# Attention and expert kernel: row maxima of the last 64 queries taken from a 128-row tile, and loads, holds, sums and maxima placed differently

**Profiler page.** One profiled execution on the slowest core, in us unless ns is written; L12 is line 12 of the kernel. 1 busy time (PEld: TensorE's weight loads), 2 busy tenths in 40 slices (PEclk: granted clock), 3 DMA queues, 4 the chain that ended last, 5 costly groups with the idle time before them and its releaser, 6 DMA issues.

```text
span 1177.7 us, 19244 instructions
## 1 busy us (share of the span) xinstructions
PE 1059.6 (90%) x6683; PEld 855.5 (73%) x6684; DVE 538.7 (46%) x969; ACT 351.1 (30%) x581; POOL 272.2 (23%) x163
## 2 busy tenths in 40 slices
PE   7998978788887879989998997899999999999998
PEld 3665645555555658768877875699998999989997
DVE  5566555465354445462254245444343434434332
ACT  3333224223312132351152244332222223222222
POOL 1334245245225233260043025500000000000000
PEclk9898978978887999999999998799999999999999
DMA  3121231123113385271155134401000000000000
GB/s 85 53 64 50 67 105 51 50 72 113 60 28 82 108 298 177 90 267 53 36 166 190 50 111 162 141 1 28 28 27 27 27 20 6 27 27 1 28 1 27
DMA packets 43080, 88.41 MB, mean 75 GB/s; under 512 B 13968, under 2 KB 13968, under 8 KB 43024
## 3 DMA queue, kind: packets, MB, share of 16 engines
q1 hardware_dynamic: 33216, 65.35, 17.3%
q10 hardware_dynamic: 6768, 12.32, 3.2%
q0 software_dynamic: 3040, 9.96, 3.1%
HBM read 67.68 MB, written 19.94 MB: 74 GB/s over the span
## 4 chain that ended last, share of the span: by engine, by line
PE 67%; issue 15%; DVE 6%; POOL 4%; DMA 4%; ACT 2%; ACTq 1%; SPq 1%; DVEq 0%; POOLq 0%
PE ps L920 17%; PE ps L933 17%; PE ps L872 5%; PE ps L554 4%; POOL wparts L435 3%; PE ps L849 3%; PE ps L649 2%; DMA stage<-weights 2%; PE ps L625 2%; PE ps L524 2%; PE ps L638 2%; DVE negmax L1257 2%; PE ps L562 2%; PE ps L512 1%; PE ps L714 1%
## 5 line engine op out<-in xcount | busy, mean ns | idle before, releaser
L920 PE MATMUL ps<-th,wparts 128*128 128x384 f32 x768 | 198.3, 339 | 4.5 <-ACT orow L1175 3.0
L933 PE MATMUL ps<-wparts,gh 128*128 128x512 f32 x576 | 179.5, 393 | 0.0
L920 PEld LDWEIGHTS ps<-th,wparts 128*128 128x128 f32 x768 | 142.1, 190 | 12.8 <-issue 3.9
L920 PE MATMUL ps<-tl,wparts 128*128 128x384 f32 x384 | 130.3, 339 | 0.0
L849 PE MATMUL ps<-wparts,xh 128*128 x368 | 116.9, 399 | 12.8 <-DVE xl L1452 9.6
L435 POOL TENSOR_TENSOR wparts<-stage,wparts 128x1024 fp32r<-128x1024 f32 x32 | 89.0, 2794 | 156.1 <-ACT wparts L983 155.9
L872 PE MATMUL ps<-wparts,hh 128*128 x352 | 113.4, 404 | 10.1 <-issue 3.9
L933 PEld LDWEIGHTS ps<-wparts,gh 128*128 128x128 f32 x576 | 106.7, 188 | 18.2
L933 PE MATMUL ps<-wparts,gl 128*128 128x512 f32 x288 | 113.8, 395 | 0.0
L1538 DVE TENSOR_SCALAR act_g<-act_g 128x384 f32<-128x384 f32 x96 | 34.5, 359 | 168.6 <-ACT act_g L1164 168.6
L1164 ACT ACTIVATE act_g<-ps 128x384 f32<-128x384 f32 x96 | 47.2, 492 | 179.9 <-PE ps L920 179.3
(11 more groups left out here) (216 smaller groups left out, 1712.1 us busy)
## 6 DMA issues: line engine op xcount, KB each, us to landing
stage<-weights SPq DMA_DIRECT2D x52, 512.0 KB, 4.4
stage_first<-weights SPq DMA_DIRECT2D x28, 512.0 KB, 5.1
xs<-x_sorted ACTq DMA_DIRECT2D x24, 256.0 KB, 2.7
y_slots<-yrow ACTq DMA_DIRECT2D x23, 256.0 KB, 2.1
kraw<-kT SPq DMA_DIRECT2D x16, 288.0 KB, 2.8
qraw<-qT SPq DMA_DIRECT2D x16, 288.0 KB, 3.3
out<-orow SPq DMA_DIRECT2D x18, 256.0 KB, 2.1
vbuf<-v_main SPq DMA_DIRECT2D x16, 256.0 KB, 2.6
```

The source lines that it names most:

```text
L920: mm = nc.tensor.matmul(ps[:, H_B[f % 2], 0:GN], wparts[:, at:at + P], x[:, r, c, :], start=c == 0 and x is th and part == 0, stop=c == DC ...
L933: mm = nc.tensor.matmul(ps[:, j, :], x[:, f % RING, P * j:P * j + P], wparts[:, at:at + D], start=f == 0 and x is gh and part == 0, stop=f ...
```

**Timings so far.**

- median of 3 runs: 1183.83 us (1182.02 to 1185.07)
- the profiled execution, its own time: 1179.4 us
- span of its trace: 1177.7 us
- granted TensorE clock, mean: 0.948

**Task.**

```python
B, H, S, D = q.shape                     # (4, 8, 576, 64), float32
scores = 1.0 / np.sqrt(D) * np.matmul(q, k.transpose(0, 1, 3, 2))
scores = np.where(causal, -1000000000.0, scores)
scores = scores - scores.max(-1, keepdims=True)
a = np.exp(scores)
a /= a.sum(-1, keepdims=True) + 1e-09
local = np.matmul(a, v)
mem_ret = np.einsum('bhsd,bhde->bhse', phi(q), M_prev)
mem_out = mem_ret / (np.einsum('bhsd,bhd->bhs', phi(q), z_prev)[..., None] + 1e-06)
x = g * mem_out + (1 - g) * local        # rows of (2304, 512)
# then: logits = x @ w_gate, top-1 of 8 experts (512 -> 1024 -> 512),
# then x @ w_in -> elu -> @ w_out (512 -> 2048 -> 512)
```

**Modification.**

- The tail step is gone. The maxima of the last 64 queries come from a tile of the last 128 queries (448 to 575) in fp32r: keys 320 to 575 in step 1, keys 0 to 319 in step 3; a small minimum joins the two negated maxima, and the products that add the maximum take it from all 128 partitions with the last 64 columns of the identity.
- Step 1 is query tile 1 and half of the last tile, step 2 is tile 3, step 3 the other half.
- Maxima step 2 goes before unit 2, step 3 before the transposes, the memory product before the last two transposes; the sums of keys are split off the weighing (`weigh_sums`) and follow maxima step 1.
- Weight piece m + 1 is loaded in the iteration of pair m, once the low part of piece m is made; before, piece m was loaded in the iteration of pair m.
- VectorE copies the held rows before the query work of the routing pair, and takes `query_low`, `key_low` and the denominators at other places among the maxima. The logits of the routing pair are spread among the maxima.

```diff
--- before.py
+++ after.py
@@ -123,6 +123,7 @@
             gbuf = sb(p1, "gbuf", [P, 4, H])
             negmax = sb(p1, "negmax", [P, 2, QT, 2], BF16)
             denom = sb(p1, "denom", [P, 2, 2, QT])
+            tail_most = sb(p1, "tail_most", [P, 2, 2])
             rinv = sb(p1, "rinv", [P, 2, QT])
             onesf = sb(p1, "onesf", [P, GROUP])
             minv = sb(p1, "minv", [P, 2, 2, QT])
@@ -231,6 +232,9 @@
         RANKS_B = (B_MAX + 1, B_MAX + 1, B_MAX + 1, B_REST)
         COPIES = (BANK - FREE - QT * E + E) // E
 
+        ROW_TILES = (((0, 0, P), (2 * P, 0, 3 * P)), ((P, 0, 2 * P), (S - P, MAIN // 2 + TAIL, S)),
+                     ((3 * P, 0, 4 * P),), ((S - P, 0, MAIN // 2 + TAIL),))
+
         A_B, TURN_B, Y_B = 4, (5, 6), 2
         H_B, T_B = (3, 6), (4, 5, 7)
 
@@ -310,9 +314,9 @@
                         load_pair(b, m + 2, True)
                     if m + 1 < PB or more:
                         load_values(b, m + 1, m > 0 or prev)
-                    if prev and m:
-                        sp.wait_ge(w_lo[(m - 1) % 2], (b - 1) * 2 + (m - 1) // 2 + 1)
-                        load_weights(b - 1, m, 0, 0)
+                    if prev and m + 1 < PB:
+                        sp.wait_ge(w_lo[m % 2], (b - 1) * 2 + m // 2 + 1)
+                        load_weights(b - 1, m + 1, 0, 0)
                 if prev:
                     store_routed(b - 1)
                     sp.wait_ge(w_lo[1], b * 2)
@@ -503,32 +507,19 @@
             def mask_keys(out, at, stop):
                 return nc.tensor.matmul(out, negtri[at, at], identb[at, at], start=False, stop=stop)
 
-            def row_scores(b, m, tiles):
+            def row_scores(b, m, step):
 
                 r, at = m % 2, 0
-                for i in tiles:
-                    keys = P * (i + 1)
+                for first, low, high in ROW_TILES[step]:
+                    keys = high - low
                     for h in range(2):
-                        nc.tensor.matmul(ps[:, B_MAX + h, at:at + keys], qhi[half(h), r, P * i:P * i + P],
-                                         khi[half(h), r, 0:keys], start=True, stop=False)
-                    for h in range(2):
-                        mm = nc.tensor.matmul(ps[:, B_MAX + h, at + P * i:at + keys], identb[:], negtri[:],
-                                              start=False, stop=True)
+                        mm = nc.tensor.matmul(ps[:, B_MAX + h, at:at + keys], qhi[half(h), r, first:first + P],
+                                              khi[half(h), r, low:high], start=True, stop=high < first + P)
+                    if high == first + P:
+                        for h in range(2):
+                            mm = nc.tensor.matmul(ps[:, B_MAX + h, at + keys - P:at + keys], identb[:], negtri[:],
+                                                  start=False, stop=True)
                     at += keys
-                mm.then_inc(s_done, 1)
-
-            def row_scores_tail(b, m):
-
-                r = m % 2
-                for h in range(2):
-                    nc.tensor.matmul(ps[half(h), B_MAX, :], qraw[half(h), r, MAIN:S], kraw[half(h), r, 0:MAIN],
-                                     start=True, stop=True)
-                for h in range(2):
-                    nc.tensor.matmul(ps[half(h), B_MAX + 1, 0:TAIL], qraw[half(h), r, MAIN:S],
-                                     kraw[half(h), r, MAIN:S], start=True, stop=False)
-                for h in range(2):
-                    mm = nc.tensor.matmul(ps[half(h), B_MAX + 1, 0:TAIL], identb[half(h), half(h)],
-                                          negtri[half(h), half(h)], start=False, stop=True)
                 mm.then_inc(s_done, 1)
 
             def maxima(b, m, step):
@@ -541,10 +532,7 @@
                         pe.wait_ge(memx_done, pair)
                 else:
                     pe.wait_ge(max_done, pair * STEPS + step)
-                if step < STEPS - 1:
-                    row_scores(b, m, ((0, 2), (1,), (3,))[step])
-                else:
-                    row_scores_tail(b, m)
+                row_scores(b, m, step)
 
             def block(out, m, j, first, last, stop=True):
 
@@ -565,8 +553,8 @@
                     at = MAIN - first
                     for h in range(2):
                         mm = nc.tensor.matmul(out(h)[:, at:at + TAIL],
-                                              negmax[half(h), r, QT - 1, 0:1].to_broadcast([HD, P]),
-                                              identb[half(h), half(h)], start=False, stop=True)
+                                              negmax[:, r, QT - 1, h:h + 1].to_broadcast([P, P]),
+                                              identb[:, P - TAIL:P], start=False, stop=True)
                 return mm
 
             def unit(b, m, u, prev):
@@ -609,8 +597,8 @@
                     mask_keys(ps[half(h), B_REST, 0:TAIL], half(h), False)
                 for h in range(2):
                     mm = nc.tensor.matmul(ps[half(h), B_REST, 0:TAIL],
-                                          negmax[half(h), r, QT - 1, 0:1].to_broadcast([HD, HD]),
-                                          identb[half(h), half(h)], start=False, stop=True)
+                                          negmax[:, r, QT - 1, h:h + 1].to_broadcast([P, HD]),
+                                          identb[:, P - TAIL:P], start=False, stop=True)
                 mm.then_inc(u_done, 1)
 
             def memory(b, m, with_ranks=False):
@@ -651,6 +639,10 @@
                 for h in range(2):
                     nc.tensor.matmul(ps[half(h), B_REST, MAIN - FRONT:S - FRONT], vtail[half(h), r, :],
                                      tailT[half(h), r, :], start=False, stop=True)
+
+            def weigh_sums(b, m, more_units):
+
+                pair, r = b * PB + m, m % 2
                 pe.wait_ge(front_copied, pair + 1)
                 if more_units:
                     pe.wait_ge(keys_added, (pair + 1) * 3)
@@ -746,17 +738,19 @@
                     weigh_rest(*last, True)
                 if behind:
                     maxima(b, m + 1, 1)
+                if older:
+                    weigh_sums(*last, True)
+                if behind:
+                    maxima(b, m + 1, 2)
                 unit(b, m, 2, prev)
                 if behind:
-                    maxima(b, m + 1, 2)
+                    maxima(b, m + 1, 3)
                 if older:
                     rows_of_front(*last)
                 if behind:
-                    maxima(b, m + 1, 3)
+                    memory(b, m + 1, prev and m == 2)
                 if older:
                     rows_of_rest(*last)
-                if behind:
-                    memory(b, m + 1, prev and m == 2)
 
             def routing_pair(b, m, last):
 
@@ -769,22 +763,25 @@
                 weigh_rest(*last, True)
                 pe.wait_ge(xt_copied, (b - 1) * QT + 2)
                 turn_pair(b - 1, (2, 3))
+                weigh_sums(*last, True)
                 unit(b, m, 2, True)
                 pe.wait_ge(xt_copied, (b - 1) * QT + 4)
                 turn_pair(b - 1, (4,))
                 pe.wait_ge(rest_copied, b * PB + m)
-                for i in range(QT - 1):
-                    logits(b - 1, i)
+                logits(b - 1, 0)
+                logits(b - 1, 1)
                 pe.wait_ge(xt_copied, b * QT)
                 maxima(b, m + 1, 0)
-                logits(b - 1, QT - 1)
+                logits(b - 1, 2)
+                logits(b - 1, 3)
                 maxima(b, m + 1, 1)
+                logits(b - 1, 4)
                 maxima(b, m + 1, 2)
                 pe.wait_ge(lg_copied, b)
                 rows_of_front(*last)
                 maxima(b, m + 1, 3)
+                memory(b, m + 1)
                 rows_of_rest(*last)
-                memory(b, m + 1)
 
             def batch(b, prev, more):
                 for m in range(PB):
@@ -815,6 +812,7 @@
 
             weigh_front(B - 1, PB - 1)
             weigh_rest(B - 1, PB - 1, False)
+            weigh_sums(B - 1, PB - 1, False)
             rows_of_front(B - 1, PB - 1)
             rows_of_rest(B - 1, PB - 1)
             for low in w_lo:
@@ -1248,15 +1246,17 @@
 
                 dve.wait_ge(s_done, (b * PB + m) * STEPS + step + 1)
                 most = negmax[:, m % 2, :, :]
+                at = 0
+                for first, low, high in ROW_TILES[step]:
+                    scores_of = ps[:, B_MAX:B_MAX + 2, at:at + high - low]
+                    if first == S - P:
+                        ins = nc.vector.tensor_reduce(tail_most[:, step // 2, :], scores_of, AX_X, ALU.max, negate=True)
+                    else:
+                        ins = nc.vector.tensor_reduce(most[:, first // P, :], scores_of, AX_X, ALU.max, negate=True)
+                    at += high - low
                 if step == STEPS - 1:
-                    ins = nc.vector.tensor_reduce(most[:, QT - 1, 0:1], ps[:, B_MAX:B_MAX + 2, :]
```

(25 more changed lines are left out.)

**Outcome.** Change in run time: -1.4%.

| | before | after |
|---|---|---|
| median of 4 runs, us | 1183.65 (1182.02 to 1185.07) | 1167.21 (1162.60 to 1170.44) |
| ratio to before | | 0.9859, 95% interval 0.9822 to 0.9895 |
| span of the profiled execution, us | 1177.7 | 1164.8 |
| granted clock, mean | 0.948 | 0.943 |

The kernel became 16.4 us faster. About 48 us had been forecast, and the time lies above the stated range (1112 to 1164 us).

A forecast was written before the change was run, and what follows sets the result against it. The prediction took TensorE, in order of issue, to bound the attention phase. Gains of 20, 6, 8 and 11 us made 45 us, plus 3 us for the clock, giving 1136 us, between 1112 and 1164 us.

The forecast's parts named there:

- The late load holds ScalarE, and through it TensorE: 20 us.: Attention phase: with the load one pair of heads earlier, 20 of TensorE's 25.7 us waiting for the sums' copy go.
- the clock: Whole kernel: fewer pauses may lift the granted clock; only 3 us added, because the routing pairs keep their pauses.
- Held rows first: 6 us.: Attention phase: holding rows before the query work takes 6 us off TensorE's 14.2 us of waits for held rows.
- 0.7 us less TensorE time per pair for the tail, 11 us.: Tail scores: four fp32r products and two mask products replace fp32 ones, saving about 0.7 us per pair, 11 over 16.
- VectorE takes about 0.8 us more per pair and a tiny minimum, mostly hidden.: Tail maxima: VectorE reads 1152 score columns instead of 576, about 0.8 us more per pair plus a minimum, mostly hidden.
- the sum: Attention phase: the forecast's total of its gains, 45 us, before 3 us for the clock.
- 8 us of the waits for maxima go.: Memory product and tail scores: more TensorE work before each maximum is needed removes 8 us of 7.6 and 4.5 us.
- A slower end through the longer VectorE chain: 1192 us.: VectorE's chain, about 1 us longer per pair, precedes the next pair's first unit; removed waits only move; slower: chance 0.05.

**Why the prediction was right in its direction and wrong in its size.**

The measured outcome, 16.4 us gained, comes mainly from two large terms of opposite sign. Loading each weight piece one pair earlier, alone, took the kernel from 1185.1 to 1155.7 us: 29.4 us gained. The 128-row tail then gives most of it back: with the fp32 tail in its place and all else of the change kept the kernel took 1149.5 us, against 1167.2 us for the change, 17.7 us lost. The cost of the tail is VectorE's reads. When VectorE read only 32 columns per head instead of 256 and 320, leaving the other keys out of the maximum, with TensorE's work as it was, the kernel took 1145.4 us; when one such added read and the small minimum were put into the kernel with the fp32 tail, it took 1165.0 us.

- **"The late load holds ScalarE, and through it TensorE: 20 us."** Right in mechanism, too small in size: 29.4 us alone, with the third and fourth pair of the second batch down from 24.93 and 26.49 to 17.41 and 20.76 us. TensorE's 25.7 us of waits were not all of it; in the first of these two pairs the granted clock rose from 0.74 to 1.00 (in the other 0.86 and 0.84), and for the clock the prediction had only 3 us in all. Within the whole change the same load is worth only 13.3 us (1180.5 us with the load late again). There VectorE's choice of experts holds up the first of these pairs even so: it took 24.37 us with the early load, 24.63 us with the late one. With the early load a product of that choice took 2.44 us beside a GpSimd subtraction in two of three batches, with the late load 0.20 us in all; moving the choice behind later maxima gave 1147.3 us.
- **"Held rows first: 6 us."** The wait fell by 5.7 us, from 14.2 to 8.5 us. What it is worth by itself was not run; all moves together gained 6.3 us over the load alone, within the spread of the runs.
- **"0.7 us less TensorE time per pair for the tail, 11 us."** Far too large. In a plain pair (no expert work, full clock) TensorE's work became about 0.15 us shorter: the pair took 16.55 us with the fp32 tail and 17.21 us with the new one, 0.66 us more, while two of its steps came 0.56 and 0.26 us later. From start to start the fp32 tail step took 1.15 us and the new products 0.54 + 0.35 us, so the products themselves save 0.26 us. Part of it goes back in the products that add the maximum, now over all 128 rows: where such products follow the 64-column ones, the stretch around them took 0.37 us, against 0.15 us with 64 rows per head.
- **"VectorE takes about 0.8 us more per pair and a tiny minimum, mostly hidden."** This is the step that failed. The size of the reads was right, 0.82 + 0.68 + 0.16 us against 0.76 us; the sum put their cost at nothing and gave no reason. Hidden they were not: in a plain pair TensorE waits 0.48 us ahead of step 2, behind the first of the tail's reads, and 0.31 us ahead of the memory product, behind the second and the minimum, where the kernel with the fp32 tail lists no wait. Counted from start to start the delays are 0.56 and 0.26 us. Scores of successive steps go to the same two banks, so the read of one step stands between two steps of TensorE whatever VectorE's share of busy time (49%) is.
- **"8 us of the waits for maxima go."** The opposite: TensorE's three largest waits for maxima rose from 17.2 us (7.6 at the memory product, 4.5 at the tail scores, 5.1 at the other score steps) to 27.6 us. 15.7 us of these stand at the tail's reads and the minimum behind them (6.9 and 8.8), 10.2 us ahead of step 1, which waits for the maxima of step 0, and 1.7 us ahead of step 3.
- **"A slower end through the longer VectorE chain: 1192 us."** The rival named the right mechanism and was given 5%. It came true beside the gain.

Per plain pair the tail costs 0.66 us; times 16 that would be 10.6 us of the 17.7. In the profiled runs the attention phase ends, at the first warming products, at 370.8 us with the new tail and at 360.8 us with the old. That the two figures meet is partly luck: pair by pair the difference lies between -4.9 and +5.4 us, because the granted clock differs too (the first pair alone took 17.14 us at 0.83 and 12.10 us at 1.00). The added reads in the kernel with the fp32 tail ended the phase at 375.6 us, 14.8 us later. The remaining 7 us of the 17.7 fall in the expert phase, whose code is the same: from the first warming products to the last ones it took 360.3 us with the new tail and 353.0 us with the old. The tail does not seem to set that time. It took 353.1 us with the fp32 tail and the added reads, 354.1 us with the new tail and the late load, and 360.0 us with the load alone. What does is open.

VectorE's price of a read follows its columns. The Trainium skill, page "VectorE: DVE Perf Modes", section "The TRN2 errata — SBUF-src ops pay a fixed extra latency per instruction", gives 120 cycles plus one per element at 0.96 GHz for a read from PSUM, and by it 640 and 512 columns are an estimated 792 and 658 ns. The trace agrees within 4%: 823 and 680 ns were measured. By the same rule the fp32 tail's read of 576 columns, with the two heads one above the other, is an estimated 725 ns; 760 ns were measured, 5% more. The new layout puts the heads side by side and so doubles the columns.

**What to carry to other kernels.**

Before work is taken off the busiest engine, look at what the engine that answers it must read: data side by side that could be stacked on the partitions doubles its columns, and where two steps share a buffer the reader's time stands between them, even at 49% busy. A load that an engine waits for in program order holds up everything queued behind that wait, so it is worth issuing as soon as its buffer is free; alone that was worth more here (29.4 us) than the whole change. Look then at what the earlier data sets off: here a GpSimd subtraction moved onto VectorE's small operations. Time such parts singly: here a sum of about -29.4, -6.3 and +17.7 us (the middle one within the spread) hid both the good part and the bad one.

**What the runs showed of the hardware.**

- Short waits can cost more than their length, through TensorE's clock. In the kernel after, the third pair of the second batch took 24.37 us at a granted clock of 0.72 after a wait of 2.33 us; with the wait's cause moved it took 16.98 to 17.05 us at 1.00. 0.72 is a mean over stretches at 2.4 and at 1.2 GHz. The wait alone does not decide it: in the third batch the same place had a wait of 1.16 us and a clock of 0.96; the first pair of the second batch took 17.88 us at 1.00 in one kernel and 22.36 us at 0.71 in another, with waits of about 0.6 and 1.1 us in both; and the first pair of all, the same code in the kernel before and in the one with the load alone, took 14.72 us at 0.79 and 12.50 us at 1.00, with the same waits of 1.32 and 0.95 us.
- Small VectorE operations beside GpSimd's: the 128x40 product that makes `onehot` took 2.44 us when it started at 144.30, 0.01 us after a GpSimd subtraction of 2.40 us; the same operation took 0.20 us at its later place. The same happened in another of the three later batches, and in none of them in the kernel before or with the load late again. The Trainium skill, page "SBUF — State Buffer", section "SBUF: two separate sides", says of the port pair which both engines use that it is "an exclusive lock, not a bandwidth split"; the trace agrees, as GpSimd's operation started first and VectorE's ended 0.05 us after it.
